# Order of the next tile's x preparation, of the weight splits and of a table load in the head of a fused convolution and two-MLP kernel

### Which function is being tuned?

```python
w = np.exp(w - np.max(w, axis=-1, keepdims=True))
w = w / (np.sum(w, axis=-1, keepdims=True) + 1e-09)
out = np.einsum('hk,bskhg->bshg', w, x_unf)        # 7 taps, 8 heads of 24 channels
...
h = x @ w_in                                       # first MLP, 192 -> 2048
g = np.where(pos, h, np.where(neg, 0.0, (h + beta) ** 2 / (4.0 * beta)))
return (g @ w_out).astype(np.float32)              # 2048 -> 192
...
h = x @ w_in                                       # second MLP
g = h * (1.0 / (1.0 + np.exp(-1.702 * h)))
return (g @ w_out).astype(np.float32)
```

### Which lines change?

For each next tile the rest channels are loaded and turned first and the main channels after them; GpSimd's convolution starts with the rest channels, which run two taps ahead; its weight residues go to other points, for the chunks of w_in in two halves that each wait for their own rounded half. ScalarE's rounding of the weights goes to other slots, its products and roundings of x in the first two tiles too. `first_ups` starts step 1 before the last product of step 0. One activation with the gate's function on one column (`gelu_first`) stands behind the first Exp.

```diff
+        gelu_first = sb("gelu_first", [P, 1])
...
-        MAIN_ADDS = [3, 6, 10, 12, 15, 18]
+        MAIN_ADDS = [7, 10, 13, 16, 18, 19]
-        REST_ADDS = [4, 7, 9, 13, 16, 19]
+        REST_ADDS = [3, 5, 8, 11, 14, 17]
...
-        PREP_FIRST = dict(turn={2: [0], 3: [1], 4: [2]}, products={4: [0], 5: [1], 7: [2, 3], 9: [4], 10: [5], 11: [6]},
+        PREP_FIRST = dict(turn={2: [BATCH], 3: [0], 4: [1]},
+                          products={5: [0], 6: [1], 7: [2], 8: [3], 10: [4], 11: [5], 12: [6]},
                           hi={13: [0], 14: [1], 15: [2]})
-        PREP_SECOND = dict(turn={3: [0], 5: [1], 7: [2]}, products={8: [0, 1], 9: [2, 3], 10: [4], 11: [5], 12: [6]},
-                           hi={13: [0], 14: [1], 15: [2]})
-        PREP = dict(turn={2: [0, 1], 3: [2]}, products={3: [0, 1], 4: [2], 5: [3, 4], 6: [5], 7: [6]},
+        PREP_SECOND = dict(turn={3: [BATCH], 5: [0], 8: [1]},
+                           products={8: [0], 9: [1, 2], 10: [3], 11: [4], 12: [5], 13: [6]},
+                           hi={14: [0], 15: [1, 2]})
+        PREP = dict(turn={2: [BATCH, 0], 3: [1]}, products={3: [0, 1], 4: [2], 5: [3, 4], 6: [5], 7: [6]},
                     hi={10: [0], 11: [1], 12: [2]})
...
             for part in range(W_PIECES):
                 load_piece(0, part)
                 load_piece(1, part)
-            for n in range(2, 5):
+            for n in range(2, 6):
                 load_raw(n)
             load(1)
-            for n in range(5, 10):
+            for n in range(6, 10):
                 load_raw(n)
...
-                pool.wait_ge(x_turn_done, tile * X_TURNS)
-                multiply_rest(0).then_inc(conv_step, 1)
-                multiply_rest(1).then_inc(conv_step, 1)
-                split_between(0)
-                split_between(1)
-                add_main(1)
+                pool.wait_ge(x_turn_done, (tile - 1) * X_TURNS + 1)
+                next_rest(0)
+                next_rest(1)
+                split_after(2)
                 pool.wait_ge(conv_step, base + 2)
                 add_rest(1).then_inc(conv_step, 1)
-                multiply_rest(2).then_inc(conv_step, 1)
+                next_rest(2)
+                pool.wait_ge(conv_step, base + 4)
+                add_rest(2).then_inc(conv_step, 1)
+                next_rest(3)
+                split_after(6)
+                add_main(1)
...
                     for k in range(pieces):
+                        if k == 0:
+                            pool.wait_ge(w_hi_ready, hi_count(n) - 1)
+                        if k == pieces // 2:
+                            pool.wait_ge(w_hi_ready, hi_count(n))
...
-            for n in range(2, 6):
+            for n in range(2, 5):
                 split_weights(n)
-            convolve(1, between=(None, None, 6, 7))
+            convolve(1, between=[(2, 5), (6, 6), (15, 7)])
             split_x(1, 1)
             split_weights(8)
-            split_weights(9)
             sum_y(0)
             split_y_rest(0, 0)
-            split_weights(10)
-            convolve(2, between=(11, 12, None, 13))
+            split_weights(9)
+            convolve(2, between=[(6, 10), (6, 11), (15, 12), (19, 13)])
...
+                pe.wait_ge(w_hi_ready, 1)
+                pe.wait_ge(x_from_act, 2)
+                begin(0)
+                pe.wait_ge(rest0_ready, 1)
+                pe.wait_ge(x_from_dve, 1)
+                add_rest(0)
+                begin(1)
+                pe.wait_ge(x_from_dve, 2)
+                end(0)
+                add_rest(1)
+                end(1)
...
-            SPLIT_SLOTS = {1: [(4, 0), (4, 1)], 3: [(5, 0), (5, 1)], 6: [(6, 0), (6, 1)], 8: [(7, 0), (7, 1)],
-                           12: [(8, 0)], 15: [(8, 1)], 16: [(9, 0)], 18: [(9, 1)], 19: [(10, 0)], 21: [(10, 1)],
-                           22: [(11, 0)], 23: [(11, 1)], 24: [(12, 0), (12, 1)], 25: [(13, 0), (13, 1)],
+            SPLIT_SLOTS = {1: [(4, 1)], 2: [(5, 0)], 3: [(5, 1)], 4: [(6, 0), (6, 1)], 9: [(7, 0), (7, 1)],
+                           15: [(8, 0)], 16: [(8, 1)], 19: [(9, 0)], 21: [(9, 1)], 22: [(10, 0)], 23: [(10, 1)],
+                           24: [(11, 0), (11, 1)], 26: [(12, 0)], 27: [(12, 1)], 28: [(13, 0)], 29: [(13, 1)],
                            32: [(14, 0), (14, 1)], 33: [(15, 0), (15, 1)]}
...
             nc.scalar.activation(tap_e[:, :, :], taps[:, :, :], ACT.Exp).then_inc(tap_exp, 1)
+            nc.scalar.activation(gelu_first[:, :], half[:, :], ACT.Gelu_apprx_sigmoid)
...
             split_weights(3)
+            split_weights(4, 0)
             run_head(slot)
```

More of the change, by code:

```diff
@@ L247, in main_convolved @@
         def main_convolved(tile):
-            return conv_done(tile) - 1
+            return conv_done(tile - 1) + MAIN_ADDS[-1]
         def rest_convolved(tile):
-            return conv_done(tile)
+            return conv_done(tile - 1) + REST_ADDS[-1]
         X_TURNS = BATCH + 1
@@ L506, in load @@
                     rows = turned_rows(x, b)[:, bass.ds(tile * TILE_BLOCKS, TILE_BLOCKS), :]
[L507 to L512, removed]
                     for g in range(DR // TURN):
@@ L517, in load @@
                                      rows[:, :, d:d + TURN]).then_inc(rest_x_moved, 16)
+                for b in range(BATCH):
+                    rows = turned_rows(x, b)[:, bass.ds(tile * TILE_BLOCKS, TILE_BLOCKS), :]
+                    for g in range(DM // TURN):
+                        dst = x_blocks[g * TURN:(g + 1) * TURN, b * SPAN:(b + 1) * SPAN]
+                        sp.dma_start(dst.rearrange("t (u c) -> t u c", c=TURN), rows[:, :, g * TURN:(g + 1) * TURN]
+                                     ).then_inc(main_x_moved, 16)
             MAIN_BLOCKS, REST_BLOCKS = DM // TURN, DR // TURN
@@ L611, in add_rest, with convolve, split_after @@
                 return nc.gpsimd.tensor_tensor(rest_sum, rest_sum, rest_prod[k % 2], ALU.add)
-            def convolve(tile, between=(None, None, None, None)):
+            def convolve(tile, between=()):
                 base = conv_done(tile - 1)
+                def split_after(step):
+                    for at, n in between:
+                        if at == step:
+                            split_weights(n)
                 def add_main(k):
@@ L621, in add_main, with next_rest @@
                     nc.gpsimd.tensor_tensor(x_sum_flat, x_sum_flat, x_prod[k], ALU.add).then_inc(conv_step, 1)
-                def split_between(at):
-                    if between[at] is not None:
-                        split_weights(between[at])
+                def next_rest(k):
+                    if k > 2:
+                        pool.wait_ge(conv_step, base + REST_ADDS[k - 3])
+                    multiply_rest(k).then_inc(conv_step, 1)
                 if isinstance(tile, int) and tile == 1:
@@ L639, in convolve @@
                 add_rest(1).then_inc(conv_step, 1)
-                multiply_rest(2).then_inc(conv_step, 1)
-                add_main(2)
[L642 to L648, removed]
+                next_rest(2)
@@ L649, in convolve @@
+                pool.wait_ge(conv_step, base + 4)
[3 more added lines that the diff above has]
+                add_main(1)
+                pool.wait_ge(conv_step, base + 6)
+                add_rest(3).then_inc(conv_step, 1)
+                next_rest(4)
+                add_main(2)
+                pool.wait_ge(conv_step, base + 9)
+                add_rest(4).then_inc(conv_step, 1)
+                next_rest(5)
                 add_main(3)
-                pool.wait_ge(conv_step, base + REST_ADDS[1])
@@ L651, in convolve @@
-                multiply_rest(4).then_inc(conv_step, 1)
+                pool.wait_ge(conv_step, base + 12)
+                add_rest(5).then_inc(conv_step, 1)
+                next_rest(6)
+                split_after(15)
                 add_main(4)
[L653 to L656, removed]
+                pool.wait_ge(conv_step, base + 15)
@@ L657, in convolve @@
+                add_rest(6).then_inc(conv_step, 1)
                 add_main(5)
[L658 to L661, removed]
                 add_main(6)
-                pool.wait_ge(conv_step, base + 17)
-                add_rest(6).then_inc(conv_step, 1)
-                split_between(3)
+                split_after(19)
@@ L687, in split_weights @@
                 hi, lo = split_views(n)
-                pool.wait_ge(w_hi_ready, hi_count(n))
                 if isinstance(lo, tuple):
+                    pool.wait_ge(w_hi_ready, hi_count(n))
                     ins = nc.gpsimd.tensor_tensor(lo[1], raw_view(n)[:, :, DM:D], hi[:, :, DM:D].bitcast(FP32),
@@ L796, in first_ups, with begin @@
                 banks = [bank1(step)[:, :] for step in steps]
[L798 to L801, removed]
+                def begin(k):
                     nc.tensor.matmul(banks[k], in_hi[0][:, cols[k]], hi[:, :], start=True, stop=False)
@@ L804, in first_ups, with add_rest, end @@
```

(15 more changed lines are left out.)

### What did one profiled run look like?

One profiled execution on the slowest core, in us unless ns is written; L12 is line 12 of the kernel. 1 busy time (PEld: TensorE's weight loads), 2 busy tenths in 40 slices (PEclk: granted clock), 3 DMA queues, 4 the chain that ended last, 5 costly groups with the idle time before them and its releaser, 6 DMA issues.

```text
span 1133.7 us, 26023 instructions
## 1 busy us (share of the span) xinstructions
PE 1124.6 (99%) x9622; PEld 1004.4 (89%) x9622; DVE 801.4 (71%) x1149; ACT 771.7 (68%) x1356; POOL 411.0 (36%) x424
## 2 busy tenths in 40 slices
PE   8999999999999999999999999999999999999998
PEld 6779899988889988889888989888999899998998
DVE  7876777777777777777777777777777777766643
ACT  6886766767667666776767667676676767766564
POOL 7866722507135061440615316062250713400000
PEclk9999999999999999999999999999999999999999
DMA  6220000000000000000000000000000000000001
GB/s 177 66 61 15 16 15 14 3 15 15 15 15 9 8 15 15 15 15 4 13 16 15 15 12 5 15 15 15 16 5 12 15 16 1 13 5 1 15 7 24
DMA packets 104741, 21.48 MB, mean 19 GB/s; under 512 B 98496, under 2 KB 103360, under 8 KB 104640
## 3 DMA queue, kind: packets, MB, share of 16 engines
q1 hardware_dynamic: 104496, 19.95, 9.0%
q10 hardware_dynamic: 144, 0.03, 0.0%
HBM read 13.66 MB, written 6.29 MB: 18 GB/s over the span
## 4 chain that ended last, share of the span: by engine, by line
PE 93%; DVE 2%; ACT 2%; POOL 1%; issue 1%; DVEq 0%; POOLq 0%
PE acc_all L980 3%; PE acc_all L951 3%; PE acc_all L983 3%; PE acc_all L977 3%; PE acc_all L947 3%; PE acc_all L945 3%; PE h_all L901 3%; PE h_all L906 3%; PE h_all L908 3%; PE h_all L910 3%; PE h_all L904 3%; PE acc_all L975 3%; PE h_all L880 3%; PE h_all L878 3%; PE acc_all L959 3%; PE acc_all L972 3%
## 5 line engine op out<-in xcount | busy, mean ns | idle before, releaser
L1582 DVE TENSOR_TENSOR g_lo<-gate,g_hi 128x512 fp32r<-128x512 f32 x232 | 211.2, 910 | 151.6 <-ACT g_hi L1342 149.8
L1365 ACT ACTIVATE g_hi<-h_all 128x512 fp32r<-128x512 f32 x256 | 153.2, 598 | 198.0 <-PE h_all L912 178.3
L1587 DVE TENSOR_TENSOR g_lo<-h_all,g_hi 128x512 fp32r<-128x512 f32 x256 | 176.9, 691 | 99.4 <-ACT h_all L1368 96.5
L1342 ACT ACTIVATE g_hi<-gate 128x512 fp32r<-128x512 f32 x232 | 146.1, 630 | 89.8 <-DVE gate L1576 89.5
L1569 DVE TENSOR_SCALAR clip<-h_all 128x512 f32<-128x512 f32 x255 | 174.7, 685 | 29.4 <-PE h_all L910 27.8
L1323 ACT ACTIVATE clip<-clip,half 128x512 f32<-128x512 f32 x255 | 182.7, 716 | 7.4 <-DVE clip L1569 4.0
L1576 DVE TENSOR_TENSOR gate<-h_all,clip 128x512 f32<-128x512 f32 x232 | 160.4, 692 | 13.9 <-ACT clip L1323 7.9
L1368 ACT ACTIVATE h_all<-h_all 128x512 f32<-128x512 f32 x256 | 152.4, 595 | 0.0
L596 POOL TENSOR_TENSOR y_part<-y_part,raw 64x512 f32<-64x512 f32 x15 | 19.3, 1288 | 352.4 <-ACT raw L1391 322.4
L951 PE MATMUL acc_all<-g_lo,w_down 64*128 64x512 f32 x232 | 91.0, 392 | 0.0
L949 PE MATMUL acc_all<-g_lo,w_down 64*128 64x512 f32 x232 | 90.7, 391 | 0.1
(11 more groups left out here) (432 smaller groups left out, 4959.2 us busy)
## 6 DMA issues: line engine op xcount, KB each, us to landing
out_y<-raw SPq DMA_DIRECT2D x180, 32.0 KB, 1.5
x_blocks<-in_x SPq DMA_DIRECT2D x120, 32.0 KB, 1.9
raw<-in_moe_w_out SPq DMA_DIRECT2D x6, 384.0 KB, 3.4
raw<-in_moe_w_in SPq DMA_DIRECT2D x8, 256.0 KB, 4.0
rest_blocks<-in_x SPq DMA_DIRECT2D x60, 32.0 KB, 1.9
raw<-in_moe_w_in SPq DMA_DIRECT2D x3, 512.0 KB, 3.2
stage<-in_moe_w_out SPq DMA_DIRECT2D x2, 384.0 KB, 6.6
raw<-in_moe_w_in SPq DMA_DIRECT2D x4, 128.0 KB, 5.4
```

The costliest lines, as they stand in the source:

```text
L1342: nc.scalar.activation(g1_hi[step.s % G_RING][:, :], gate1_of(step)[:, :], ACT.Copy).then_inc(g1_hi_ready, 1)
L1365: nc.scalar.activation(gate2_hi(step)[:, :], src, ACT.Gelu_apprx_sigmoid).then_inc(g2_hi_ready, 1)
L1582: nc.vector.tensor_tensor(g1_lo[k][:, :], gate1_of(step)[:, :], g1_hi[k][:, :].bitcast(FP32), ALU.subtract).then_inc(g1_lo_ready, 1)
L1587: nc.vector.tensor_tensor(gate2_lo(step)[:, :], bank2(step)[:, :], gate2_hi(step)[:, :].bitcast(FP32), ALU.subtract).then_inc(g2_lo_ready, 1)
```

### How fast was the old version?

| what | value |
|---|---|
| time, median of 3 runs | 1137.09 us (1136.55 to 1137.4) |
| profiled execution | 1135.65 us, span 1133.7 us |
| TensorE busy | 1124.6 us, 99% of the span |
| VectorE, ScalarE, GpSimd busy | 801.4, 771.7, 411.0 us |
| TensorE's share of the chain that ended last | 93% |
| TensorE idle from 30 to 50 us | 2.25 us |
| TensorE idle from 140 to 1000 us | 0.0 us |
| TensorE's wait for ScalarE's g_hi, L933 | 0.3 us, once |
| ACT_TABLE_LOAD on ScalarE | 1.28 us at 1.24, 1.28 us at 72.89 |

### What was expected?

The prediction took TensorE to bound the kernel, with only its idle time removable. Gains of 3.1 us less losses of 5.0 us made it about 1.9 us slower, taken as 1138.8 us, range 1136.0 to 1140.8.

### Did it help?

Run time stayed within half a per cent, up by 0.32%.

The changed kernel takes 1139.9 us (median of 8 runs, 1138.91 to 1140.41), the kernel before, run beside it, 1135.95 us (8 runs). The ratio is 1.0032 with a 95% interval of 1.0021 to 1.0043: 0.3% slower. The profiled execution took 1138.91 us with a span of 1136.9 us.

The account below looks back on a forecast made before the run.

Parts of the forecast that it names:

- 3.1 us of gains: Head of the kernel: 2.6 us of TensorE waits won, plus 0.5 us around ScalarE's slot 24.
- 5.0 us of losses: TensorE waits about 0.7 us for chunk 9 in slot 24 and about 4.3 us for tile 2's x.
- the term for tile 2: Before TensorE's first tile 2 matmul, slot 32: x_rest's rounding behind slot 31's gate costs about 4.3 us.
- The gain in the first tile: Head: TensorE's waits for w_out residues and x_lo go, both counted as won, 2.6 us.
- The first part: Head, two places: GpSimd takes the w_out residues earlier, so TensorE's 2.3 us of waits go.
- The second part: First step: step 1 begins inside TensorE's wait for x_lo, winning 0.3 us.
- Chunk 9: TensorE's slot 24: chunk 9 now follows y_rest on GpSimd, ending at 70.7, so TensorE waits about 0.7 us.
- Slot 24 and the table load: ScalarE's slot 24 loses one product, part of its splits and the table load; 0.5 us gained with small gaps.
- The loop: Steady loop: keeps its slots and shows no idle time, so nothing counted.
- The way to the other side: Slot 31: x_rest's rounding holds TensorE about one microsecond or less; 1134.8 us. Faster by over 0.2% had chance 0.12.

### Why was the prediction right, and what it left out?

The forecast was 1138.8 us. It rested on a sum, 3.1 us of gains less 5.0 us of losses, so 1.9 us slower. The changed kernel took 1139.9 us, against 1135.95 us for the kernel before; the ratio 1.0032 is 3.6 us. The direction and the main cause were right, and the size of the loss was not: it is about twice the sum. The time came out as near as it did in part by luck. The forecast started from 1137.09 us, the median of the first three runs of the kernel before, and eight runs gave 1135.95 us. And the errors partly cancelled: read from the trace, the gains were 4.3 us and not 3.1, and the losses 7.1 us and not 5.0, with 0.5 us more in the loop. A slowdown of over 0.2%, which is what came, had been given the lesser chance, 0.37 against 0.51 for a time within 0.2%.

In what follows a slot is one step of the schedule, a 16th of the hidden width for one tile of 512 tokens, and a chunk is one of the 16 pieces in which the weights are split into a rounded part and a residue.

**Main cause.** The change moved the rounding of `x_rest` for tile 2 from ScalarE's slot 30 to slot 31. ScalarE's slot 31 starts with a gate whose input TensorE finishes at the very start of its slot 32, right before it needs the residue of that `x_rest`. So the chain of gate, square, unpacking, rounding and GpSimd's residue, which had run beside a slot of matmuls, became a wait. The prediction priced it at 4.3 us from the distance between the gate and the matmul in the old trace; it measured 4.5 us. Moving the same rounding by one slot in the kernel before, and nothing else, made it 6.0 us slower (1141.56 against 1135.57 us). Moving it back in the changed kernel made it equal to the kernel before (1135.48 against 1135.57 us). One reading on the way was wrong: the prediction says that TensorE had waited for this residue before, too. It had not; the residue was ready 0.05 us ahead, with no idle time in front of the matmul.

**Left out: the clock.** The prediction ended the loss with the wait. Behind the wait TensorE ran at a granted clock of 0.50 for about three microseconds, with matmuls of 0.62 us where 0.39 is usual. From one gate of the second MLP to the next, slot 32 took 10.80 us in place of 4.66, which is 6.14 lost, 4.50 of it the wait and 1.64 the clock. With the wait filled by 20 matmuls of no use the clock stayed at 1.00 and the kernel took 1137.49 us, against 1139.9 for the changed one. So the term for tile 2 should have been 6.1 us in place of 4.3.

**The gain in the first tile.** The prediction counted 2.6 us: 2.3 us of waits for the residues of `w_out` and 0.3 us for `x_lo` in the first step. The first part was right: the waits are gone and tile 1 starts 2.75 us earlier. The second part won nothing that shows. With the first steps back in their old order, in the version with the second tile's old plan, the wait for `x_lo` was back and 0.7 us long. Yet that version took 1133.29 us, against 1133.0 and 1133.54 us with the new order. Its slot 0 reached the square at 16.16 us, the same as in the kernel before and in the changed one. The gain for `w_out` came by another way than the one predicted, which was only that the residues are taken earlier. Moving chunk 7's residue forward in the kernel before, and nothing else, turned the 2.0 us wait into 1.8 us of waits for ScalarE's g_hi (1136.36 against 1135.57 us). In the changed kernel GpSimd starts its convolution at 21.8 us in place of 27.0: the rest channels are turned first, and the residue of chunk 5, which waits for ScalarE, no longer stands ahead of it. The new order of the first tile's loads, turns, convolution and splits, without the other parts, is worth 1.5 us (1134.12 against 1135.57 us).

**Chunk 9.** It was predicted that chunk 9, now behind `y_rest`, holds TensorE for 0.7 us (its own numbers, 70.7 less 69.93, give 0.8). It held the one product for 0.93 us; the list of waits shows only 0.44 us of it as idle.

**Slot 24 and the table load.** Counted as 0.5 us. Between the product that needs chunk 9 and slot 31 the lead grew from 2.11 to 3.33 us, 1.2 us. Moving the table load to the start accounts for about 0.3 us of it: in two pairs of kernels that differ in it, VectorE went from slot 24 to slot 25 in 5.47 against 5.75 us and in 5.65 against 5.92 us. How the other 0.9 us divide between the lighter slots 24 and 25 and a recovery behind chunk 9's wait is not shown.

**The loop.** Counted as nothing. The lag grew from 2.81 us behind slot 32 to 3.35 us at 1012 us. From about 185 to 918 us, measured between the same two steps, five kernels with the old order of the later tiles took 733.43 to 733.54 us and nine with the new one 733.85 to 734.13 us, with no wait of TensorE in that stretch before or after the change. One of the five is the fastest version with the old order put back. So the new order costs about half a microsecond in the loop; by what mechanism stays open.

**The way to the other side** that the prediction named was that the rounding in slot 31 does not hold TensorE. It does. But with the second tile's plan of before, the rest of the change is a gain: 1133.0 us against 1135.57 (ratio 0.9975), and with a lighter slot 24 and the old order in the loop 1132.21 us against 1135.54 (ratio 0.9971).

### What carries over to other kernels?

Before moving a step one slot later, look at what the slot's first instruction waits for: if that is the product right ahead of the consumer, the move costs the whole chain, however short the step. Price a new TensorE wait with the clock that may fall behind it, here 1.6 us on top of 4.5, and in the traces of two runs also on top of waits of 1.8 and 2.0 us. When a full engine is late, moving one piece forward moves the wait; look for its idle time earlier and for the input that keeps it from starting.

### What did the runs show of the hardware?

- A wait of TensorE of 1.8 us (x_rest's rounding back in slot 30) and one of 2.0 us (the kernel before with the early table load and the new first steps) were each followed by about three microseconds at a granted clock of 0.50, at 1.7 and 1.6 us lost. The wait of 2.0 us in the profiled execution of the kernel before was not.
- The same kernel can lose the clock in one execution and not in the next. Of the 93 executions of the kernel before that ran beside the experiments, 24 had a mean granted clock of 0.998 and a median of 1136.26 us; the other 69, at 0.999 or 1.000, had one of 1135.47 us. The seven sets with the second tile's old plan, where neither long wait is left, had no execution below 0.999 among 68. What decides it is open.
- With the wait filled by matmuls whose results are overwritten, the granted clock stayed at 1.00.
- A table load on ScalarE took 1.28 us, and the next activation started 1.30 us after the load began, as at 72.89 and 74.19 us in the kernel before. The Trainium skill gives about the same for the load itself in "ScalarE: Activation LUTs", section "What ACT_TABLE_LOAD costs", but adds a drain of about 1.4 us for a switch; the traces here show no such time, since the activation ahead of the load ended at 72.88 us, and the measurement decides.
